# The second MLP takes its token chunks two at a time, in attention's banks and buffers

### What is the reference?

```python
local   = softmax(causal(q @ k.T / sqrt(64))) @ v              # 4 x 8 heads, 576 x 64
mem_out = (phi(q) @ M_prev) / (phi(q) @ z_prev + 1e-6)         # phi(x) = where(x > 0, x, exp(x) - 1) + 1
x = sigmoid(beta) * mem_out + (1 - sigmoid(beta)) * local      # -> 2304 x 512
h = x @ w_in1                                                  # 2304 x 2048
x = where(h >= 1, h, where(h <= -1, 0, (h + 1) ** 2 / 4)) @ w_out1
h = x @ w_in2                                                  # second MLP
out = maximum(0.01 * h, h) @ w_out2                            # 2304 x 512
```

### Which lines change?

In the second MLP, eight of the nine chunks are taken in four groups of two. A double group has 16 units instead of 2 x 8. In each, `hidden` makes one block of 128 hidden columns for 512 tokens (12 matmuls of 512 columns), and `output` adds it to the outputs of both chunks, in the four banks `At` that attention used. The split inputs alternate between `PTh`/`PTl` (attention's weights) and `Xh`/`Xl`; raw inputs and outputs use the dead tile `prob`, so that they no longer share `xraw`. The ragged chunk becomes the last group, alone, in `Yp`. Loads and splits of inputs get new ticks. The first MLP is as before.

```diff
-SECOND = [0, 1, 2, 3, 4, 5, 6, 8, 7]
+FIRST_UNIT = [UNITS * c for c in range(CHUNKS + 1)] + [UNITS * (CHUNKS + 2 * d) for d in range(1, 5)] + [2 * UNITS * CHUNKS]
+TWOS = 4
+LAST = CHUNKS + TWOS
+END_OF = {4 * FIRST_UNIT[i + 1]: i for i in range(LAST + 1)}
+def group(U):
+    return max(i for i in range(LAST + 1) if FIRST_UNIT[i] <= U)
+def is_double(i):
+    return CHUNKS <= i < LAST
+def inputs(i):
+    return i if i < CHUNKS else min(CHUNKS + 2 * (i - CHUNKS) + 1, 2 * CHUNKS - 1)
 def load_tick(c):
-    return G0 + 32 * (c - 1) + 6
+    return G0 + (32 * (c - 1) + 6 if c < CHUNKS else 32 * (c - 2) + 16)
...
-    return 16 * sum(4 if c == CHUNKS - 1 else 1 for c in SECOND[:i])
+    return 32 * min(i - CHUNKS + 1, TWOS) + (64 if i == LAST else 0)
...
+        late = prob[:, :, :, :].rearrange("p a h c -> p (a h c)")
+        xin = late[:, 0:2 * DT * C].rearrange("p (i j t) -> p i j t", i=2, j=DT)
+        y2 = late[:, 2 * DT * C:4 * DT * C].rearrange("p (t d) -> p t d", d=DM)
+        def x_late(i, high):
+            if (i - CHUNKS) % 2 == 0:
+                flat = (PTh if high else PTl)[:, :, :].rearrange("p a c -> p (a c)")
+            else:
+                flat = (Xh if high else Xl)[:, :, :, :].rearrange("p a j t -> p (a j t)")
+            return flat.rearrange("p (j t) -> p j t", j=DT)
+        def x_late_chunk(c, high, j):
+            half = (c - CHUNKS) % 2
+            return x_late(CHUNKS + (c - CHUNKS) // 2, high)[:, j, C * half:C * half + C]
...
             def load_chunk(c):
                 i = c - CHUNKS
-                sp.wait_ge(x_lo, splits(c - 1))
-                sp.wait_ge(y_stored, 16 * min(c - 1, CHUNKS))
                 if i < 0:
+                    sp.wait_ge(x_lo, splits(c - 1))
+                    sp.wait_ge(y_stored, 16 * (c - 1))
                     sp.wait_ge(tail_stored, 16 * SLOTS)
                     sp.dma_start(xraw[:, :, :], last_dram.rearrange("j p t -> p j t")).then_inc(chunk_in, 16)
                 else:
-                    t = SECOND[i]
-                    if i >= 2:
-                        sp.wait_ge(out_stored, stores(i - 1))
-                    sp.wait_ge(y_stored, 16 * (t + 1))
-                    sp.dma_start(xraw[:, :, :], yT_dram[:, C * t:C * t + C].rearrange("(j p) t -> p j t", p=P)).then_inc(chunk_in, 16)
-            def store_chunk(c):
-                sp.wait_ge(y_out, 2 * c + 2)
-                if c < CHUNKS:
-                    sp.dma_start(yT_dram[:, C * c:C * c + C].rearrange("(j p) t -> p j t", p=P), xraw[:, :, :]).then_inc(y_stored, 16)
-                    return
-                t = SECOND[c - CHUNKS]
-                if t < CHUNKS - 1:
-                    row = S * (t % 4) + C * (t // 4)
-                    sp.dma_start(out[row:row + C, :].rearrange("(a p) d -> p a d", p=P), yout).then_inc(out_stored, 16)
+                    sp.wait_ge(t_done, turned_before(SLOTS))
+                    sp.wait_ge(x_lo, splits(c - 1))
+                    sp.wait_ge(y_stored, 16 * (i + 1))
+                    sp.dma_start(xin[:, i % 2, :, :], yT_dram[:, C * i:C * i + C].rearrange("(j p) t -> p j t", p=P)).then_inc(chunk_in, 16)
+            def store_group(i):
+                sp.wait_ge(y_out, 2 * i + 2)
+                if i < CHUNKS:
+                    sp.dma_start(yT_dram[:, C * i:C * i + C].rearrange("(j p) t -> p j t", p=P), xraw[:, :, :]).then_inc(y_stored, 16)
+                elif is_double(i):
+                    for h in range(2):
+                        t = 2 * (i - CHUNKS) + h
+                        row = S * (t % 4) + C * (t // 4)
+                        sp.dma_start(out[row:row + C, :].rearrange("(a p) d -> p a d", p=P), y2[:, 2 * h:2 * h + 2, :]).then_inc(out_stored, 16)
                 else:
                     for b in range(B):
                         row, r = S * b + 2 * C, TAIL * (b % 2)
-                        sp.dma_start(out[row:row + TAIL, :], yout[r:r + TAIL, b // 2, :]).then_inc(out_stored, 16)
+                        sp.dma_start(out[row:row + TAIL, :], y2[r:r + TAIL, b // 2, :]).then_inc(out_stored, 16)
...
             def hidden(U, a):
-                c, f = U // UNITS, 2 * (U % UNITS) + a
-                if U % UNITS == 0 and a == 0:
-                    pe.wait_ge(x_lo, splits(c))
+                i = group(U)
+                u = U - FIRST_UNIT[i]
+                f = u if is_double(i) else 2 * u + a
+                if u == 0 and a == 0:
+                    pe.wait_ge(x_lo, splits(inputs(i)))
                 if U == 0 and a == 0:
                     pe.wait_ge(max_done, tiles_before(OTHER_BANKS))
                 if a == 0:
                     after(pe, g_done, U - 1)
-                if c in (0, CHUNKS):
-                    pe.wait_ge(wa_lo, FT * (c // CHUNKS) + f + 1)
-                h = Hp[:, U % 2, C * a:C * a + C]
-                for j in range(DT):
-                    pe.matmul(h, WAh[:, f, j, :], Xh[:, c % 2, j, :], start=(j == 0), stop=False)
-                    pe.matmul(h, WAh[:, f, j, :], Xl[:, c % 2, j, :], start=False, stop=False)
-                    last = pe.matmul(h, WAl[:, f, j, :], Xh[:, c % 2, j, :], start=False, stop=(j == DT - 1))
+                if i in (0, CHUNKS):
+                    pe.wait_ge(wa_lo, FT * (i // CHUNKS) + f + 1)
+                if is_double(i):
+                    h, js = Hp[:, U % 2, :], range(2 * a, 2 * a + 2)
+                else:
+                    h, js = Hp[:, U % 2, C * a:C * a + C], range(DT)
+                for j in js:
+                    if is_double(i):
+                        xh, xl = x_late(i, True)[:, j, :], x_late(i, False)[:, j, :]
+                    elif i == LAST:
+                        xh, xl = x_late(i, True)[:, j, 0:C], x_late(i, False)[:, j, 0:C]
+                    else:
+                        xh, xl = Xh[:, i % 2, j, :], Xl[:, i % 2, j, :]
+                    pe.matmul(h, WAh[:, f, j, :], xh, start=(j == 0), stop=False)
+                    pe.matmul(h, WAh[:, f, j, :], xl, start=False, stop=False)
+                    last = pe.matmul(h, WAl[:, f, j, :], xh, start=False, stop=(j == DT - 1))
                 last.then_inc(h_done, 1)
             def output(U, a):
-                c, f = U // UNITS, 2 * (U % UNITS) + a
+                i = group(U)
+                u = U - FIRST_UNIT[i]
+                f = u if is_double(i) else 2 * u + a
                 if a == 0:
                     pe.wait_ge(g_lo, U + 1)
-                    if f == 0:
-                        after(pe, y_out, 2 * c)
-                if c in (0, CHUNKS):
-                    pe.wait_ge(wb_lo, FT * (c // CHUNKS) + f + 1)
+                    if u == 0:
+                        if i == CHUNKS:
+                            pe.wait_ge(x_sum, values_before(SLOTS))
+                        else:
+                            after(pe, y_out, 2 * i)
+                if i in (0, CHUNKS):
+                    pe.wait_ge(wb_lo, FT * (i // CHUNKS) + f + 1)
                 gh, gl = Gh[:, U % 2, C * a:C * a + C], Gl[:, U % 2, C * a:C * a + C]
-                if c < CHUNKS:
+                if i < CHUNKS:
                     for j in range(DT):
                         y, w = Yp[:, j // 2, C * (j % 2):C * (j % 2) + C], slice(P * j, P * j + P)
                         pe.matmul(y, WBh[:, f, w], gh, start=(f == 0 and j % 2 == 0), stop=False, skip_group_check=True)
...
                         last = pe.matmul(y, WBl[:, f, w], gh, start=False, stop=(f == FT - 1), skip_group_check=True)
                 else:
                     for t in range(2):
-                        w = slice(P * t, P * t + P)
-                        pe.matmul(Yp[:, t, :], gh[:, w], WBh[:, f, :], start=(f == 0), stop=False)
-                        pe.matmul(Yp[:, t, :], gh[:, w], WBl[:, f, :], start=False, stop=False)
-                        last = pe.matmul(Yp[:, t, :], gl[:, w], WBh[:, f, :], start=False, stop=(f == FT - 1))
+                        y, w = At[:, 2 * a + t, :] if is_double(i) else Yp[:, t, :], slice(P * t, P * t + P)
+                        pe.matmul(y, gh[:, w], WBh[:, f, :], start=(f == 0), stop=False)
+                        pe.matmul(y, gh[:, w], WBl[:, f, :], start=False, stop=False)
+                        last = pe.matmul(y, gl[:, w], WBh[:, f, :], start=False, stop=(f == FT - 1))
...
             def split_chunk(c):
                 sc.wait_ge(chunk_in, 16 * (c - CHUNKS + 2))
-                after(sc, h_done, 2 * UNITS * (c - 1))
+                if c < CHUNKS:
+                    sc.wait_ge(h_done, 2 * FIRST_UNIT[c - 1])
+                elif c < CHUNKS + 2:
+                    sc.wait_ge(pv_done, values_before(SLOTS))
+                else:
+                    sc.wait_ge(h_done, 2 * FIRST_UNIT[CHUNKS + (c - CHUNKS) // 2 - 1])
                 for i in range(2):
                     j = slice(2 * i, 2 * i + 2)
-                    sc.activation(Xh[:, c % 2, j, :], xraw[:, j, :], ACT.Copy).then_inc(x_hi, 1)
+                    if c < CHUNKS:
```

(57 more changed lines are left out.)

### What does the profiler show before the change?

The page is one execution under the profiler, slowest core; times in us unless marked ns, Lnnn a source line. Parts: engine busy times, 40 slices in busy tenths (PEclk is TensorE's granted clock), DMA queues, the critical chain, the costliest instruction groups (busy, mean ns, idle before and its releaser), DMA issues.

```text
span 1059.7 us, 19828 instructions
## 1 busy us (share of the span) xinstructions
PE 1033.0 (97%) x7776; PEld 960.5 (91%) x7776; DVE 408.0 (38%) x1081; ACT 534.7 (50%) x1176; POOL 434.3 (41%) x405
## 2 busy tenths in 40 slices
PE   7789999999999999999999999999999999999998
PEld 4579899999999999999999999999999999999997
DVE  5745565654554555555531146211111112111111
ACT  6666677777767677776744366222222222222221
POOL 1646664655454645545441258322222222222221
PEclk9989999999999999999999999999999999999999
DMA  6555232322322322323211065010100101001000
GB/s 193 148 133 137 53 78 66 79 64 66 83 68 59 91 54 65 85 57 83 51 28 41 19 200 180 1 41 1 40 23 19 41 1 40 20 21 40 1 21 21
DMA packets 88606, 66.54 MB, mean 63 GB/s; under 512 B 53824, under 2 KB 78016, under 8 KB 88512
## 3 DMA queue, kind: packets, MB, share of 16 engines
q1 hardware_dynamic: 87360, 61.07, 21.5%
q10 hardware_dynamic: 1152, 4.19, 1.2%
HBM read 54.53 MB, written 10.63 MB: 61 GB/s over the span
## 4 chain that ended last, share of the span: by engine, by line
PE 87%; POOL 3%; issue 3%; DMA 2%; ACT 2%; DVE 1%; SPq 1%; POOLq 0%; DVEq 0%; ACTq 0%
PE Hp L547 13%; PE Hp L549 12%; PE Hp L548 12%; PE Yp L564 6%; PE Yp L570 6%; PE Yp L571 6%; PE Yp L572 6%; PE Yp L565 6%; PE Yp L566 6%; PE At L508 4%; PE At L483 4%; PE At L432 3%; PE At L468 1%; POOL Gl L1074 1%; DMA qraw<-qq 1%
## 5 line engine op out<-in xcount | busy, mean ns | idle before, releaser
L1074 POOL TENSOR_TENSOR Gl<-Gl_raw,Gh 128x512 fp32r<-128x512 f32 x144 | 193.9, 1347 | 429.0 <-ACT Gh L759 428.8
L547 PE MATMUL Hp<-Xh,WAh 128*128 128x256 f32 x1152 | 331.3, 288 | 5.5 <-DVE Xl L933 5.5
L549 PE MATMUL Hp<-Xh,WAl 128*128 128x256 f32 x1152 | 326.3, 283 | 0.0
L548 PE MATMUL Hp<-Xl,WAh 128*128 128x256 f32 x1152 | 326.2, 283 | 0.0
L547 PEld LDWEIGHTS Hp<-Xh,WAh 128*128 128x128 f32 x1152 | 220.8, 192 | 13.6 <-DVE Xl L933 7.0
L548 PEld LDWEIGHTS Hp<-Xl,WAh 128*128 128x128 f32 x1152 | 221.0, 192 | 2.7
L549 PEld LDWEIGHTS Hp<-Xh,WAl 128*128 128x128 f32 x1152 | 220.9, 192 | 0.0
L564 PE MATMUL Yp<-Gh,WBh 128*128 128x256 f32 x576 | 170.0, 295 | 1.1 <-POOL Gl L1074 1.1
L945 DVE TENSOR_TENSOR Gl_raw<-Hp,Gl_raw 128x512 f32<-128x512 f32 x72 | 49.8, 691 | 314.6 <-ACT Gl_raw L751 314.6
L751 ACT ACTIVATE Gl_raw<-Hp 128x512 f32<-128x512 f32 x72 | 43.1, 598 | 243.7 <-PE Hp L549 243.7
L565 PE MATMUL Yp<-Gl,WBh 128*128 128x256 f32 x576 | 162.6, 282 | 0.0
(11 more groups left out here) (123 smaller groups left out, 1606.8 us busy)
## 6 DMA issues: line engine op xcount, KB each, us to landing
WAl_raw<-w_in SPq DMA_DIRECT2D x12, 512.0 KB, 4.7
WBl_raw<-w_out SPq DMA_DIRECT2D x12, 512.0 KB, 4.2
Vs_raw<-vv SPq DMA_DIRECT2D x16, 320.0 KB, 3.5
yT_scratch<-xraw SPq DMA_DIRECT2D x9, 512.0 KB, 3.9
kraw<-kk SPq DMA_DIRECT2D x16, 288.0 KB, 4.1
xraw<-yT_scratch SPq DMA_DIRECT2D x9, 512.0 KB, 3.8
bc<-rn_scratch SPq DMA_DIRECT2D x32, 128.0 KB, 3.0
out<-xraw SPq DMA_DIRECT2D x8, 512.0 KB, 2.8
```

The costliest lines, as they stand in the source:

```text
L547: pe.matmul(h, WAh[:, f, j, :], Xh[:, c % 2, j, :], start=(j == 0), stop=False)
L548: pe.matmul(h, WAh[:, f, j, :], Xl[:, c % 2, j, :], start=False, stop=False)
L549: last = pe.matmul(h, WAl[:, f, j, :], Xh[:, c % 2, j, :], start=False, stop=(j == DT - 1))
L1074: gp.tensor_tensor(Gl[:, U % 2, :], act[:, U % 2, :], Gh[:, U % 2, :].bitcast(F32), ALU.subtract).then_inc(g_lo, 1)
```

### What were the times without the change?

| | |
|---|---|
| time, median of 3 runs | 1062.54 us (1061.75 to 1063.05) |
| profiled execution, own time | 1061.53 us |
| its span in the trace | 1059.7 us |
| TensorE matmul, busy | 1033.0 us (97%), 7,776 matmuls |
| VectorE, ScalarE, GpSimd, busy | 408.0, 534.7, 434.3 us |
| mean granted TensorE clock | 0.994 of full speed |
| chain that ended last | TensorE 87% |

### What was expected?

The prediction took TensorE's matmul start-to-start pitch to bound the second MLP. From 1062.5 us it took 9.6 us off for wide matmuls and added 1.6 us for the end stores: 1054.5 us, range 1052.5 to 1057.5.

### Faster or slower?

Faster: a run takes 1.1% less time than it did.

The changed kernel takes 1051.28 us (median of 4 runs, 1050.17 to 1052.01) against 1062.78 us of the kernel before (4 runs), a ratio of 0.9893 with a 95% interval of 0.9876 to 0.991. It is faster by 11.5 us. Predicted were 1054.5 us, with a range from 1052.5 to 1057.5: the direction was right, and the gain was larger than the range allowed.

What follows compares the result with a forecast made beforehand.

Steps and rivals of the forecast that it cites:

- TensorE's pitch bounds the second MLP: Second MLP after attention: TensorE is busy without a gap up to the last unit, so start-to-start pitch sets the time.
- a pair of narrow matmuls costs more than one wide one: First GEMM, second MLP: two 256-column matmuls take 241.2 ns, one 512-column 228.3 ns, about 12.5 ns fixed cost per pair.
- The gain of the wide matmuls: First GEMM of the second MLP: 768 wide matmuls replace 1,536 narrow ones, 768 x 12.5 ns = 9.6 us off.
- the inputs' loads and splits cost nothing: Inputs of the second MLP: loaded and split some ticks ahead of their group, with no term in the sum.
- The four stores at the end: End of the kernel: the ragged chunk's four stores go last, the last one about 1.9 us later, adding 1.6 us.
- the wider copies of a double group's outputs hide: Double-group output copies: an estimated 1.2 us beside 0.60, fitting under 2.7 us of first-GEMM matmuls before the next output.

### Why the direction was right and the forecast gain too small

The main cause of the gain is the fixed cost of a matmul and its weight load. In the second MLP TensorE waits only once, for the last unit, and for the same 1.07 us in both kernels, so its pitch from start to start is the time. At a granted clock of 1.00 (2.4 GHz) a 256-column matmul starts every 120.0 ns and a 512-column one every 226.7 ns. The 256 more columns cost 106.7 ns; if the first 256 cost as much, 13.3 ns of each pitch do not depend on the columns. Each matmul has a weight load of its own, in all these kernels, so no run tells which of the two the 13.3 ns belong to. 768 matmuls fewer are 10.2 us, and 64 turns from narrow to wide fewer are another 1.3 us. Together that is the 11.5 us by which the second MLP shrank, from 408.3 to 396.8 us. The proof is the changed kernel with only its first GEMM narrow again, and all the new banks, buffers and ticks in place: its second MLP takes 408.3 us again, and the kernel 1062.9 us, a ratio of 1.0006 to the kernel before, against 1051.28 us with the wide one.

Point by point:

- **That TensorE's pitch bounds the second MLP, and that a pair of narrow matmuls costs more than one wide one: right.** Nothing else of the change moved the second MLP's time: with the first GEMM narrow again it took 408.28 us, in the kernel before 408.31.
- **The gain of the wide matmuls, put at 9.6 us (768 x 12.5 ns): too small, 11.5 us measured.** This is the step that failed. The wide pitch was read as 228.3 ns, as the mean of the 12 wide matmuls that follow 24 narrow ones. Those hold a cost of the turn: their first five steps take 1.16 us, 232 ns each, and the rest 227. The turn costs 20 ns a unit (20 / 12 = 1.7 ns of the mean). The new wide matmuls do not pay it, and with the first GEMM wide the second one, whose count and shape were rightly said to stay, no longer pays it either: 2.72 us for its 12 instead of 2.74. That is 1.3 us of the 1.9 us missed. The rest is the saving of a pair, 240.0 - 226.7 = 13.3 ns as measured: the two pitches as read, 120.6 and 228.3 ns, gave 12.9 ns, and that was rounded down to 12.5 ns. A kernel with half of the first GEMM narrow and half wide shows the turn as such: the slow starts move into the first GEMM, six wide ones taking 1.39 us instead of 1.36, and the unit takes 5.54 us, which is 12 x 120.0 + 18 x 226.7 ns + 20 ns. Its second MLP is 6.35 us longer than with the whole first GEMM wide, against 6.4 us by this sum.
- **That the inputs' loads and splits cost nothing, as they come some ticks ahead: true of the new kernel, but a gain was missed.** The kernel before lost 0.7 us once, in the first MLP's ninth chunk, because ScalarE split the second MLP's first inputs between a unit's activation and its high part, among the splits of the second MLP's weights. The changed kernel does this 22 ticks earlier. With that split alone moved back, the wait returned: 0.74 us between two starts instead of 0.12, and 46.79 us for the chunk instead of 46.08.
- **The four stores at the end, put at 1.6 us: right in cause, 1.4 us measured.** The last matmul starts 5.73 us before the end of the span, 4.34 us in the kernel before. With one store of the same bytes in place of the four, which leaves out where the rows belong, it was 4.31 us.
- **That the wider copies of a double group's outputs hide: right.** A copy of two banks takes 1.03 us on ScalarE, and TensorE has no wait for one in its timeline.

With the sizes measured, the sum is 1062.8 - 11.5 - 0.7 + 1.4 = 1052.0 us, against 1051.28 us. The rest of 0.7 us is within the spread of the runs (1050.17 to 1052.01, and 1061.75 to 1063.05 before). For the changed kernel with the first GEMM narrow again the sum is 1062.4 - 0.7 + 1.4 = 1063.1 us, and 1062.9 us were measured.

On the fixed cost the Trainium skill's "TensorE: Matmul & The Clock Gate", section "Back-to-back issue gap", gives N / 2.4 + 2.5 ns at full clock for the gap of an isolated matmul, and about 131 ns a matmul at N = 512 for a sustained stream of weight loads and matmuls. By the formula a pair would save 2.5 ns, an estimated 1.9 us for 768 pairs. Both differ from this case: 120.0 ns at 256 and 226.7 ns at 512 columns on these float32 operands, and 13.3 ns saved by a pair. The measurement decides.

### What carries over to other kernels?

When the matmul engine is never idle, count its starts: take the pitch of each shape from the steady part of a long run of the same shape, and treat the first few starts behind another shape as a cost of their own. A mean over a mixed unit puts the cost of the turn on the wrong instruction, and that cost vanishes with the turn. Before adding a piece of work on a helper engine, look at which tick it falls on: the same split cost 0.7 us between a unit's activation and its high part and nothing 22 ticks earlier.

### What did the hardware show that was not expected?

- The turn from 256-column to 512-column matmuls costs 20 ns net. In the kernel with the first GEMM narrow again, the first five steps of the second GEMM take 1.16 us (801.94 to 803.10), 232 ns each, and the other seven 1.59 us, 227 ns each; the first narrow step on the way back is 0.11 us (804.69 to 804.80) instead of 0.12. It shows in whichever GEMM the turn lies. Its mechanism stays open: no run here looked for it.
- GpSimd's 128x512 subtraction `Gl` takes 1.73 to 1.75 us in the stretch in which the second MLP's weights are split, and 1.27 us at the end of the kernel (the row at 1040.09 us of the timeline after), where VectorE has little to do. Whether the longer time had a part in TensorE's wait in the ninth chunk wasn't tried.
- The first 60 us differ from run to run. The mean granted clock there was 0.85 in the kernel after and 0.92 with the first GEMM narrow again; from 60 to 560 us it was 1.00 in both. So a single run of such a kernel is better read by stretches of its trace than by its total: the kernel with half of the first GEMM narrow came out 1.0 us above the upper figure expected, but its second MLP took what its units say, and it was 0.6 us later than the changed kernel already at the first MLP's second chunk (129.61 against 128.99 us).
